# The last rows of the first layer tile by tile, the first route's compares in two halves, and idle products round the first gather

## The edit

The last chunk's rows are signalled and copied one tile at a time, turned into three different banks, and the middle turned tile is copied by ScalarE in place of VectorE. The compares of route 0 are split into tokens' tiles 0 to 5 and 6 to 11, with a signal after each. Products whose result nobody reads (a 128x128 weight, 512 columns, 16 bit) are put on TensorE's queue: four after route 0, three after the second step of route 1, three after the first turning.

```diff
--- before.py
+++ after.py
@@ -57,6 +57,7 @@
 STEADY = {4: 6, 6: 7, 11: 8, 13: 9, 18: 10, 28: 11, 36: 12, 46: 13, 48: 14, 54: 15, 56: 16, 61: 17, 63: 18}
 FIRST = {0: 4, 2: 5, 7: 6, 9: 7, 14: 8, 16: 9, 21: 10, 31: 11, 38: 12, 47: 13, 49: 14, 54: 15, 56: 16, 61: 17, 63: 18}
 BACK = 4
+EARLY, LATE = slice(0, NT // 2), slice(NT // 2, NT)
 TURN = 59
 OHW = CH + P
 
@@ -966,16 +967,20 @@
         wihs, wils, wohs, wols = split["wihs"], split["wils"], split["wohs"], split["wols"]
         hid, relus, hhs, r32, hh = (split[n] for n in ("hid", "relus", "hhs", "r32", "hh"))
         ysb = sb("y_rows_sb", [P, CT, DM])
-        yt = [sb(f"y_t{i}", [P, DT, P]) for i in range(2)]
-
+        yt = [sb(f"y_t{i}", [P, DT, P]) for i in range(3)]
+
+        row_tile, y_tile, y_cols = (sem("first_" + n) for n in ("row_tile", "y_tile", "y_cols"))
         (hls, rows_done, ysbs, ytp, yts, logit, logits_out, counted, inverted, divided, head_high, head_low) = (
             sem("first_" + n) for n in ("hls", "rows_done", "ysbs", "ytp", "yts", "logit", "logits_out", "counted", "inverted", "divided", "head_high", "head_low"))
 
         @block.sync
         def _(sp):
-            with sp.Fori(0, CHUNKS) as c:
+            with sp.Fori(0, CHUNKS - 1) as c:
                 sp.wait_ge(ysbs, c + 1)
                 sp.dma_start(y_rows[bass.ds(c * HALF, HALF), :].rearrange("(t p) d -> p t d", p=P), ysb[:]).then_inc(stored, 16)
+            last = (CHUNKS - 1) * HALF
+            sp.wait_ge(y_tile, CT)
+            sp.dma_start(y_rows[last:last + HALF, :].rearrange("(t p) d -> p t d", p=P), ysb[:]).then_inc(stored, 16)
 
         @block.gpsimd
         def _(pool):
@@ -1096,7 +1101,13 @@
             with act.Fori(1, CHUNKS - 1) as c:
                 chunk(c, False, False)
             chunk(CHUNKS - 1, False, True)
-            chunk_rows(CHUNKS - 1)
+
+            act.wait_ge(stored, 16 * (CHUNKS - 1))
+            for t in range(CT):
+                act.wait_ge(row_tile, t + 1)
+                act.activation(ysb[:, t, :], PB[2 + t][:], ACT.Copy).then_inc(y_tile, 1)
+            act.wait_ge(ytp, (CHUNKS - 1) * CT + 2)
+            act.activation(yt[1][:], PB[6][:].rearrange("p (k c) -> p k c", k=DT), ACT.Copy).then_inc(y_cols, 1)
 
         @block.vector
         def _(dve):
@@ -1162,8 +1173,10 @@
             for a in range(2):
                 dve.tensor_copy(K["ids"][:, :, a], K["ids_i"][:, a, :])
             rest(CHUNKS - 1)
-            for t in range(CT):
-                columns(CHUNKS - 1, t)
+
+            columns(CHUNKS - 1, 0)
+            dve.wait_ge(ytp, CHUNKS * CT)
+            dve.tensor_copy(yt[2][:], PB[0][:].rearrange("p (k c) -> p k c", k=DT)).then_inc(yts, 1)
             chunk_logits(CHUNKS - 1)
 
         @block.tensor
@@ -1177,7 +1190,7 @@
                 pe.wait_ge(relus, g - 1)
                 split["hidden"](pe, g, x0, i)
 
-            def rows(g, i, start, stop):
+            def rows(g, i, start, stop, by_tile=False):
 
                 pe.wait_ge(hls, g + 1)
                 pe.wait_ge(wols, g + 1)
@@ -1186,7 +1199,10 @@
                     for n, (h_, w_) in enumerate(((hh[i], woh[i]), (hh[i], wol[i]), (hl[i], woh[i]))):
                         last = pe.matmul(PB[2 + t][:], h_[:, tc], w_[:], start=start and n == 0, stop=stop and n == 2,
                                          skip_group_check=True)
-                last.then_inc(rows_done, 1)
+                    if by_tile:
+                        last.then_inc(row_tile, 1)
+                if not by_tile:
+                    last.then_inc(rows_done, 1)
 
             def turn(c, t):
 
@@ -1244,7 +1260,7 @@
                     if not first:
                         pe.wait_ge(head_low, 1)
                     hidden(g0 + FT, x_next, 0)
-                rows(g0 + FT - 1, 1, False, True)
+                rows(g0 + FT - 1, 1, False, True, last)
 
 
             batch = DT * S
@@ -1252,12 +1268,20 @@
             with pe.Fori(1, CHUNKS - 1) as c:
                 chunk(c, HALF + (c - 1) * (batch - HALF), batch + (c - 1) * HALF, False, False)
             chunk(CHUNKS - 1, batch + HALF, None, False, True)
-            turn(CHUNKS - 1, 0)
-            turn(CHUNKS - 1, 1)
-            logits(CHUNKS - 1, 0)
-            turn(CHUNKS - 1, 2)
-            logits(CHUNKS - 1, 1)
-            logits(CHUNKS - 1, 2)
+            pe.wait_ge(logits_out, CHUNKS - 1)
+            for t in range(CT):
+                pe.wait_ge(y_tile, t + 1)
+                for k in range(DT):
+                    last = pe.transpose((PB[5], PB[6], PB[0])[t][:, k * P:(k + 1) * P], ysb[:, t, k * P:(k + 1) * P], ident[:])
+                last.then_inc(ytp, 1)
+            for t in range(CT):
+                if t == 1:
+                    pe.wait_ge(y_cols, 1)
+                else:
+                    pe.wait_ge(yts, (CHUNKS - 1) * CT + (1 if t == 0 else 2))
+                for k in range(DT):
+                    last = pe.matmul(PB[7][:, t * E:(t + 1) * E], yt[t][:, k, :], wg[:, k, :], start=k == 0, stop=k == DT - 1)
+            last.then_inc(logit, 1)
 
 
 def experts(nc, PB, ident, K, wi, wo, L, stored, y_rows, w1, w2, out):
@@ -1324,6 +1348,7 @@
 
         (asked, answered, e_ready, list_ready, w1_in0, w1_in1, w2_in0, w2_in1, gathered0, gathered1, xtp, xts, ehid, ehs, ecol, ecs, erow, ogs, scattered, sp_steps, psteps, padded) = (
             sem(n) for n in ("asked", "answered", "e_ready", "list_ready", "w1_in0", "w1_in1", "w2_in0", "w2_in1", "gathered0", "gathered1", "xtp", "xts", "ehid", "ehs", "ecol", "ecs", "erow", "ogs", "scattered", "sp_steps", "psteps", "padded"))
+        first_half = sem("first_half")
         w1_in, w2_in, gathered = (w1_in0, w1_in1), (w2_in0, w2_in1), (gathered0, gathered1)
 
         block = ctx.enter_context(nc.Block())
@@ -1478,7 +1503,12 @@
 
                 for l, (shift, j) in enumerate(LEVELS):
                     x = digit[:, 0] if l == 0 else rest[:, l]
-                    dve.tensor_tensor(cmp[:, 0:j, :], x.unsqueeze(1).broadcast_to([P, j, NT]), tabs[l][:], ALU.is_ge).then_inc(asked, 1)
+                    if not past(s, 1):
+                        for part, ready in ((EARLY, first_half), (LATE, asked)):
+                            dve.tensor_tensor(cmp[:, 0:j, part], x[:, part].unsqueeze(1).broadcast_to([P, j, NT // 2]),
+                                              tabs[l][:, :, part], ALU.is_ge).then_inc(ready, 1)
+                    else:
+                        dve.tensor_tensor(cmp[:, 0:j, :], x.unsqueeze(1).broadcast_to([P, j, NT]), tabs[l][:], ALU.is_ge).then_inc(asked, 1)
                     if l == 1 and not past(s, 1):
 
                         dve.wait_ge(stored, 16 * CHUNKS)
@@ -1555,10 +1585,16 @@
 
             def routing(s, k):
 
-                pe.wait_ge(asked, STEPS * s + k + 1)
+                compares = k < 2 * NL and k % 2 == 0
+                if compares and not past(s, 1):
+                    pe.wait_ge(first_half, k // 2 + 1)
+                else:
+                    pe.wait_ge(asked, STEPS * s + k + 1)
                 if k < 2 * NL:
                     if k % 2 == 0:
                         for t in range(NT):
+                            if t == NT // 2 and not past(s, 1):
+                                pe.wait_ge(asked, STEPS * s + k + 1)
                             last = pe.matmul(RA[:, 0:E], cmp[:, :, t], selh[:, t, :], start=t == 0, stop=t == NT - 1)
                     else:
                         last = pe.matmul(RA[:, 16:16 + E], weigh[:, k // 2, :], fills[:], start=True, stop=True)
@@ -1638,11 +1674,20 @@
                             last.then_inc(ecol, 1)
                         after(F2T * DT + d * F2T + f)
 
+            def keep_warm(n):
+
+                for _ in range(n):
+                    pe.matmul(PB[2], weigh[:, 0, :], tabs[0][:].rearrange("p j t -> p (j t)")[:, 0:4 * P], start=True, stop=True)
+
             for k in range(STEPS):
                 routing(0, k)
+            keep_warm(4)
             for k in range(AHEAD):
                 routing(1, k)
+                if k == 1:
+                    keep_warm(3)
             transposes(0, 0, 16)
+            keep_warm(3)
             expert(0, 0, 16, 2, FIRST)
             expert(1, 1, 16, 2)
             with pe.Fori(1, E // 2 - 1) as it:
```

## The computation

```python
# first layer: 1536 tokens, 512 columns, 2048 hidden
h = np.maximum(x @ w_in, 0.0)
y = h * h @ w_out
# expert layer: E = 8, cap = 1536 // 8 = 192
logits = y @ w_gate                      # 1536 x 8
order = np.argsort(-logits.flatten())    # best pair of token and expert first
for idx in order:                        # each token once, each expert at most cap tokens
    tok, e = idx // E, idx % E
    if assigned[tok] >= 0 or counts[e] >= cap:
        continue
    assigned[tok] = e; counts[e] += 1
for e in range(E):
    mask = assigned == e
    out[mask] = np.maximum(y[mask] @ w1[e], 0.0) @ w2[e]
```

## The kernel as it stood

| what | us |
|---|---|
| device time, median of 3 runs | 827.67 (827.25 to 829.22) |
| the profiled execution's own device time | 830.64 |
| its span in the trace | 828.9 |
| last products of the first layer's rows end | 550.43 |
| expert block's first VectorE operation starts | 559.45 |
| ScalarE writes the first list | 583.61 |
| first turning of gathered rows starts, ends | 589.67, 591.21 |
| first expert product starts | 592.26 |
| compare of 64 table rows on VectorE, each | 0.57 |
| TensorE's granted clock, 552 to 554 | 1.00 |
| the same, 554 to 555 | 0.70 |
| the same, 555 to 598 | 0.50 |
| the same, 598 to 599, and from 599 | 0.62, 1.00 |

### One profiled run, no edit

The page is one execution under the profiler, slowest core; times in us unless marked ns, Lnnn a source line. Parts: engine busy times, 40 slices in busy tenths (PEclk is TensorE's granted clock), DMA queues, the critical chain, the costliest instruction groups (busy, mean ns, idle before and its releaser), DMA issues. The chain is left out here.

```text
span 828.9 us, 14221 instructions
## 1 busy us (share of the span) xinstructions
PE 782.2 (94%) x4736; PEld 714.8 (86%) x4736; DVE 380.9 (46%) x875; ACT 377.0 (45%) x655; POOL 399.6 (48%) x326
## 2 busy tenths in 40 slices
PE   6899999999999999999999999982699999999986
PEld 5789889889888889999999999972699999899986
DVE  7466666666563552422232243225455345445400
ACT  3567767777677555545545554520012211211221
POOL 5467777777675986556556675630100011101001
PEclk8899999999999999999999999985599999999998
DMA  7467666674553000100000010010645364454631
GB/s 155 115 157 164 144 160 156 143 179 99 145 117 103 1 0 0 39 0 0 10 29 0 0 40 0 0 39 2 221 150 183 133 205 158 154 207 139 210 134 38
DMA packets 43687, 81.38 MB, mean 98 GB/s; under 512 B 17176, under 2 KB 17176, under 8 KB 43136
## 3 DMA queue, kind: packets, MB, share of 16 engines
q1 hardware_dynamic: 41440, 74.58, 32.0%
q0 software_dynamic: 2048, 6.29, 2.3%
q10 hardware_dynamic: 160, 0.00, 0.0%
HBM read 54.55 MB, written 6.29 MB: 73 GB/s over the span
## 5 line engine op out<-in xcount | busy, mean ns | idle before, releaser
L918 PE MATMUL banks<-xt_hi,split_parts 128*128 128x384 f32 (+1 forms) x512 | 141.3, 337 | 0.5 <-POOL split_parts L942 0.5
L310 POOL TENSOR_TENSOR pt_lo<-pt,pt_hi 128x768 fp32r<-128x768 f32 x64 | 117.7, 1845 | 48.6 <-ACT pt_hi L441 41.2
L942 POOL TENSOR_TENSOR split_parts<-w_in_sb,split_parts 128x512 fp32r<-128x512 f32 x64 | 84.9, 1327 | 85.5 <-ACT split_parts L935 84.2
L1105 DVE TENSOR_TENSOR h<-relu 128x384 f32<-128x384 f32 x64 | 42.9, 670 | 177.2 <-ACT relu L924 177.2
L1187 PE MATMUL banks<-split_parts,h_hi 128*128 128x512 f32 x384 | 120.6, 395 | 0.2
L434 ACT ACTIVATE pt<-banks 128x768 f32<-128x768 f32 x96 | 78.0, 813 | 64.9 <-PE banks L696 55.4
L552 DVE TENSOR_REDUCE mx<-banks 128x1 f32<-128x768 f32 x96 | 90.4, 957 | 27.1 <-PE banks L723 23.1
L1621 PE MATMUL banks<-x_cols,w_in_sb 128*128 128x192 f32 x512 | 97.3, 343 | 1.2 <-ACT x_cols L1401 1.1
L918 PEld LDWEIGHTS banks<-xt_hi,split_parts 128*128 128x128 f32 x512 | 93.5, 188 | 3.5 <-issue 0.9
L1635 PE MATMUL banks<-expert_hidden,w_out_sb 128*128 128x192 f32 x512 | 94.0, 334 | 0.0
L946 POOL TENSOR_TENSOR split_parts<-w_out_sb,split_parts 128x512 fp32r<-128x512 f32 x64 | 84.4, 1319 | 13.7 <-ACT split_parts L938 13.7
(11 more groups left out here) (197 smaller groups left out, 1357.7 us busy)
## 6 DMA issues: line engine op xcount, KB each, us to landing
w_in_sb<-in_moe_w SPq DMA_DIRECT2D x8, 2048.0 KB, 9.7
w_out_sb<-in_moe_w SPq DMA_DIRECT2D x8, 2048.0 KB, 8.6
w_in_sb<-in_moe_w_in SPq DMA_DIRECT2D x8, 512.0 KB, 6.8
w_out_sb<-in_moe_w_out SPq DMA_DIRECT2D x8, 512.0 KB, 5.6
w_out_sb<-in_k SPq DMA_DIRECT2D x16, 192.0 KB, 3.7
w_out_sb<-in_q SPq DMA_DIRECT2D x16, 192.0 KB, 4.1
v_raw<-in_v SPq DMA_DIRECT2D x16, 192.0 KB, 3.4
ka<-split_parts SPq DMA_DIRECT2D x16, 192.0 KB, 3.0
```

The source lines that it names most:

```text
L310: pool.tensor_tensor(pt_lo[x % 2][:], pt[j % 2][:], pt_hi[x % 2][:].bitcast(fp32), ALU.subtract).then_inc(los, 1)
L918: last = pe.matmul(PB[i][:, 0:HALF], w_[:, k, :], x_[:, xs], start=n == 0, stop=n == 3 * DT - 1)
L942: pool.tensor_tensor(wil[i], in_view(f), wih[i].bitcast(fp32), ALU.subtract).then_inc(wils, 1)
L1105: dve.tensor_tensor(h32[i][:], r32[i][:], r32[i][:], ALU.mult)
```

## Measured

The kernel now needs 0.69% less time.

| | median, us | range | ratio to before, 95% interval |
|---|---|---|---|
| before | 828.44 (6 runs) | 826.87 to 830.56 | |
| after | 822.70 (6 runs) | 819.69 to 826.37 | 0.9931 (0.9913 to 0.9948) |

The kernel became 5.7 us shorter, 0.7%. The forecast was 820.6 us, in a range from 818.4 to 823.6.

What follows compares the result with a forecast made beforehand. Between 550.4 and 592.3 us the kernel was taken as one serial chain, so what leaves the chain leaves the time. Tail 3.4 + compares 1.4 + clock 2.3 = 7.1 us, giving 820.6 us, 8 in 10 between 818.4 and 823.6.

Steps and rivals of the forecast that it cites:

- The tail: Last rows to gate products: copying by tiles, unbroken turning and full-clock gate records end TensorE near 555.5, not 558.9; 3.4 us off.
- The compares in halves: Route 0: starting the count after the first half saves about 0.4 us at two levels, 0.2 at three; 1.4 us.
- way to slower that was named: Six-wide compares lose VectorE's fast rate (+3 us), idle products delay turning by 2, tail gains only 3; 830 us, slower 0.02.
- The clock: Before the first expert: idle products fill TensorE from 582 to 592, clock rises near 590; 2.3 us expected.
- the forecast's 3.4 us for what the low clock costs there: Turning and first expert: sixteen slow records and the turning carry some 3.4 us of excess at clock 0.50.
- nothing is given back further down: Behind the serial stretch, routing steps and weight loads move along with the expert and have slack; no size given.

## Afterwards

### Why the forecast came true, and where it was wrong

**The main cause.** The kernel became faster because the last chunk's tail (copying, turning and gate products behind the last rows of the first layer), which runs with nothing beside it, shrank from 9.02 to 4.60 us. With that part of the change alone the kernel took 824.15 us, a ratio of 0.9938 to the kernel before (0.9915 to 0.9961). The whole change has 0.9931 (0.9913 to 0.9948), at 822.70 us. A second set of four runs of it gave 824.05 us, above the forecast range's end of 823.6, at a ratio of 0.9940 (0.9919 to 0.9960) to the kernel before in that set.

**The tail was forecast at 3.4 us and gave 4.4.** The mechanism was right: copies that start under the last rows, turning without a break, the gate's products at full clock. Made to wait for all rows again, the first copy cost 1.0 us. The term was mis-sized because the gate's records were reckoned at 0.14 us each, after the first eight before (1.14 us). The clock had already fallen, at 554.4, within those eight, which run from 553.62 to 554.76; with the clock at 1.00 throughout, 24 of them take 2.85 us, 0.12 each. The turning, too, took 1.4 us to the first gate product and not 1.6. Of the 4.4 us some 1.5 are the clock, estimated from the last 16 records: 3.42 us before, 1.9 at 0.12 us each. What the three banks and the second copying engine give, each by itself, no run separates.

**The compares in halves were forecast at 1.4 us and gave 1.14.** In the chain of waits, from the compare to the next VectorE operation behind the count, the first level of 128 table rows went from 1.84 to 1.58 us, and one of 64 rows from 1.53 to 1.33. Strips six elements wide cost VectorE next to nothing: the two halves of 768 elements took 1.04 us together, the whole compare 0.95. The missing 0.3 us lies in the counts of the two levels of 128 rows, which waited inside for the second half (1.02 us from start to end, 0.88 before). So the way to slower that was named, that they would lose VectorE's fast rate, did not come about.

**The clock is the step that failed.** The forecast said that the ten idle products "fill TensorE from 582 to 592 nearly without a gap", that the clock would therefore be back near 590, 2 us ahead of the first expert product, and that this gives 2.3 us. The clock was back 5.6 us behind the first expert product, where before it had been 6.5, and turning and first expert together gained 0.34 us. Without the idle products the stretch from the last rows to the second gather took 57.96 us, with them 57.63 and 57.44. The filling came true in the main: from the first list's products to the first expert product TensorE was busy for 9.32 of 10.36 us, where before it had been 5.29 of 10.27; in its emptiest part, from 582 to 584, it was busy for 1.40 us of 2. What failed is the step from there to the clock. It stayed at 0.50 through all of this stretch and for 8.2 us behind TensorE's last gap, until 592.4. A return about 6 us behind dense work had been taken for a rule from a single event, which it is not. With the same instructions on TensorE, 1.1 us later and as dense (9.36 of 10.22 us), the clock came back 1.0 us behind the first expert product and not 5.6. Why is open; what is shown is that dense work in that stretch does not by itself fix the moment.

What brought the clock back in time was more work, and earlier. With 35 more idle products, from the route's second step on and numerous enough to fill the gaps at full clock too, the clock was back 13.8 us ahead of the first expert product and stayed. The turning then took 0.89 us and not 1.54, and the kernel 818.98 us, a ratio of 0.9883 (0.9861 to 0.9905). From the first turning to the second gather it took 20.78 us where the kernel before took 24.24, so the forecast's 3.4 us for what the low clock costs there was right in size. With 22 more it was back nearly as early (13.2 us ahead), but fell again 3.4 us later, behind a microsecond in which TensorE had been left with 0.04 us of work; that kernel had the ratio of the change itself, 0.9931.

**The sum.** 3.4 + 1.4 + 2.3 = 7.1 us were forecast, and 4.4 + 1.1 + 0.3 came, less 0.05 of the gather: 5.85 in the trace and 5.7 in the medians. That the total lies in the range is in part luck: the tail gave 1.0 us more, which made up for half of the 2.0 us that the clock did not give. That nothing is given back further down was right within the spread: from the second gather to the last scatter eight traces of seven kernels need 206.8 to 212.7 us. The three traces of kernels without idle products in the expert block are the longest (211.5, 211.9 and 212.7, against 206.8 to 209.5 in the five others). In each of the three the clock fell to 0.50 and came back once more among the later experts' products, and in none of the five. Whether that is chance was not tested.

The Trainium skill, TensorE: Matmul & The Clock Gate, section "What's actually happening", says that the monitor behind the clock gate (which sets TensorE's granted clock) runs freely and does not start anew with a kernel, so that the moment at which the clock rises depends on where work falls in it. The move from 5.6 to 1.0 us when the work came 1.1 us later agrees with that in kind. In size it does not: the section has that moment vary by about half a microsecond, here it moved by 4.6, and the measurement decides. The two traces of the same program, 5.6 and 5.5 us, neither need it nor speak against it.

### What to carry to other kernels

Where a stage has nothing to overlap with, look at its last operations tile by tile: let the copy of the first tile start under the products of the last, give each tile its own bank, and share the copies between two engines. Here this took 4.4 us off a tail of 9.0, and where the engines wait can be read from the timeline beforehand.

Idle products to hold the clock are a gamble when they are few: ten, just ahead of the work, made TensorE busy for 90% of the stretch and yet did next to nothing. Size them by their length at full clock, since that is how long they fill a gap once they have worked, begin them well ahead, and look at the granted clock of each microsecond of the serial stretch. Do not forecast the moment of the clock's return from a single event.

### What the hardware showed that was not expected

- The clock's return is not at a fixed distance behind the same work: 6.9 us behind the last three idle products in one trace and 2.3 in another, with the same instructions on TensorE.
- It fell 0.4 us after TensorE's last gate product in the changed kernel (the product ended at 554.5, the clock fell at 554.9) and 2.6 us after it where the first copy waited and the products ended a microsecond later (555.5 and 558.2). In all seven traces with the new tail the gate's products ran at 1.00, but the margin is thin: in the second trace of the changed kernel the clock fell 0.1 us behind them.
- With 22 more idle products the clock rose (573.3) and fell again 3.4 us later (576.7), though the last of them had ended only 1.6 us before.
- With 35 more idle products the counting products of 2 and 8 columns between them ran at clock 1.00 from 572.4 on; in every other trace the first list was written with the clock at 0.50.
